# The last 128 rows of a fused kernel's output: indirect scatter, or zeroed, read back and stored plainly

### What is the reference?

```python
def _moe2_ref(x, modality_id, w_gate, modality_bias, w1, w2):
    logits = x @ w_gate + modality_bias[modality_id]        # N=2304, D=512, E=8, F=1024
    e_idx = np.argmax(logits, axis=1)
    ...                                                     # probs = softmax(logits)
    gate_w = probs[np.arange(N), e_idx]
    out = np.zeros((N, D), dtype=np.float32)
    for e in range(E):
        mask = e_idx == e
        h = np.maximum(x[mask] @ w1[e], 0.0)
        out[mask] = gate_w[mask, None] * (h @ w2[e])
    return out
```

### What was edited?

The last 128 rows of the output are no longer scattered. SyncE zeroes them once, early, from a zero tile. When all small experts' scatters and those of blocks 0 to 4 have landed, SyncE reads the 128 rows back into SBUF (`last_rows`), and GpSimd holds back the wide blocks' scatters until they are in. After the last down step VectorE multiplies the product in PSUM by a gate that is zero for tokens of other experts, adds `last_rows`, and SyncE stores the result with one plain DMA and waits for it. GpSimd's last wait is for one scatter fewer.

```diff
@@ solu_sp
+            sp.wait_ge(consts, 3)
+            zeros = slots[:, 0:SUB].unsqueeze(1).to_broadcast([P, DM // SUB, SUB])
+            sp.dma_start(out[T - P:T, :].rearrange("p (b n) -> p b n", n=SUB), zeros).then_inc(out_zeroed, 16)
@@ wide_block_act
-            for tt in range(4):
+            for tt in range(4 if o + 2 < BLOCKS else 3):
@@ wide_block_dve
             if o + 2 < BLOCKS:
                 wide_rest_x(dve, o + 2, 0)
                 wide_rest_x(dve, o + 2, 1)
+                return
+
+            dve.tensor_scalar(last_gate[:, :], tok_rev[:, NT - 1:NT], id_rev, None, ALU.is_equal).then_inc(last_gated, 1)
+            dve.wait_ge(last_gated, 1)
+            dve.tensor_tensor(last_gate[:, :], last_gate[:, :], tok_pair[:, 2 * NT - 1:2 * NT], ALU.mult).then_inc(last_gated, 1)
+            dve.wait_ge(last_gated, 2)
+            dve.wait_ge(last_in, 16)
+            dve.wait_ge(ly_ready, 2 * BLOCKS)
+            dve.scalar_tensor_tensor(out=lead_y[3], in0=lead_y_ps[1][:, :], scalar=last_gate[:, :], in1=last_rows,
+                                     op0=ALU.mult, op1=ALU.add).then_inc(last_out, 1)
@@ solu_pool
+            pool.wait_ge(out_zeroed, 16)
             lead_block_pool(pool, 0)
@@ experts_sp
             entries(sp, load)
+
+            sp.wait_ge(others_done, 1)
+            sp.dma_start(last_rows, out[T - P:T, :]).then_inc(last_in, 16)
+            sp.wait_ge(last_out, 1)
+            sp.dma_start(out[T - P:T, :], lead_y[3]).then_inc(last_stored, 16)
+            sp.wait_ge(last_stored, 16)
@@ experts_pool
+            pool.wait_ge(scattered, 16 * total)
+            pool.wait_ge(lscattered, 32 * ENTRIES_AT)
+            pool.sem_inc(others_done, 1)
+            pool.wait_ge(last_in, 16)
             for o in range(ENTRIES_AT, BLOCKS, 2):
                 wide_block_pool(pool, o)
 
-            pool.wait_ge(scattered, 16 * total)
-            pool.wait_ge(lscattered, 32 * BLOCKS)
+            pool.wait_ge(lscattered, 32 * BLOCKS - 16)
```

More of the change, by code:

```diff
@@ L167, in fused_kernel @@
         lead_rows = sb("lead_rows", NT)
+        last_gate = sb("last_gate", 1)
         tok_row = sb("tok_row", NT)
@@ L215, in fused_kernel @@
         lead_y = [work[:, at_ * DM:(at_ + 1) * DM] for at_ in (4, 5, 0, 1)]
+        last_rows = xT[:, T + DM:T + 2 * DM]
         wide_h_hi, wide_h_lo = w_hi[:, 0:FC * HALF], w_hi[:, FC * HALF:2 * FC * HALF]
@@ L322, in fused_kernel @@
         lscattered = sem("lscattered")
+        out_zeroed = sem("out_zeroed")
+        others_done = sem("others_done")
+        last_in = sem("last_in")
+        last_gated = sem("last_gated")
+        last_out = sem("last_out")
+        last_stored = sem("last_stored")
         w1_in = [[sem(f"w1_in{b}_{part}") for part in range(2)] for b in range(2)]
```

### What did one profiled run look like?

The page is one execution under the profiler, slowest core; times in us unless marked ns, Lnnn a source line. Parts: engine busy times, 40 slices in busy tenths (PEclk is TensorE's granted clock), DMA queues, the critical chain, the costliest instruction groups (busy, mean ns, idle before and its releaser), DMA issues.

```text
span 591.0 us, 10967 instructions
## 1 busy us (share of the span) xinstructions
PE 576.5 (98%) x3609; PEld 460.2 (78%) x3610; DVE 299.0 (51%) x690; ACT 227.3 (38%) x709; POOL 145.1 (25%) x170
## 2 busy tenths in 40 slices
PE   8999999999999999999999999998999999999995
PEld 4777777768887888888888878997989545888883
DVE  4888888686665866566665613358112112220200
ACT  4888988742333333434434322211122201221210
POOL 6776767530100001422233000010001111011011
PEclk9999999999999999999999999999999999999999
DMA  9777678100000160000000000000951370001001
GB/s 196 180 172 198 172 179 186 49 1 19 36 18 19 65 256 18 35 18 18 18 21 33 18 19 1 34 36 27 406 189 35 124 239 25 1 19 51 1 24 43
DMA packets 68878, 47.24 MB, mean 80 GB/s; under 512 B 54744, under 2 KB 56760, under 8 KB 68848
## 3 DMA queue, kind: packets, MB, share of 16 engines
q1 hardware_dynamic: 64560, 40.49, 23.7%
q0 software_dynamic: 1920, 5.77, 2.7%
q10 hardware_dynamic: 2368, 0.59, 0.6%
HBM read 37.40 MB, written 9.96 MB: 80 GB/s over the span
## 4 chain that ended last, share of the span: by engine, by line
PE 94%; DVE 2%; DMA 2%; issue 1%; ACT 0%; ACTq 0%; POOL 0%; POOLq 0%; DVEq 0%
PE pair L616 17%; PE bank L616 17%; PE pair L1031 10%; PE bank L1046 9%; PE bank L1157 7%; PE pair L1145 6%; PE pair L753 5%; PE bank L781 4%; PE bank L764 4%; PE pair L735 4%; PE pair L1231 3%; PE pair L1824 2%; PE pair L1802 2%; PE pair L749 2%; PE bank L1251 1%; DMA arena<-in_k 1%
## 5 line engine op out<-in xcount | busy, mean ns | idle before, releaser
L616 PE MATMUL pair<-w_hi,wide_x 128*128 128x512 f32 x288 | 98.1, 399 | 0.0
L616 PE MATMUL bank<-w_hi,wide_x 128*128 128x512 f32 x288 | 92.0, 390 | 0.0
L616 PEld LDWEIGHTS bank<-w_hi,wide_x 128*128 128x128 f32 x288 | 54.0, 188 | 12.9 <-issue 1.7
L1102 POOL DMA_INDIRECT out<-work,lead_sidx x18 | 18.0, 1002 | 186.9 <-ACT work L1201 79.7
L616 PEld LDWEIGHTS pair<-w_hi,wide_x 128*128 128x128 f32 x288 | 54.1, 188 | 11.2 <-issue 0.3
L1701 POOL TENSOR_TENSOR rstd<-ln_small 128x1 f32 (+1 forms) x18 | 16.8, 931 | 175.0 <-DVE ln_small L684 175.0
L1031 PE MATMUL pair<-wide_x,lead_hi 128*128 128x256 f32 x320 | 58.2, 284 | 0.0
L616 PE MATMUL pair<-w_lo,wide_x 128*128 128x512 f32 x144 | 56.1, 389 | 0.0
L616 PE MATMUL bank<-w_lo,wide_x 128*128 128x512 f32 x144 | 56.0, 389 | 0.0
L1031 PEld LDWEIGHTS pair<-wide_x,lead_hi 128*128 128x128 f32 x320 | 50.1, 192 | 0.3
L1031 PE MATMUL pair<-wide_x,lead_lo 128*128 128x256 f32 x160 | 45.3, 283 | 0.0
(11 more groups left out here) (245 smaller groups left out, 1149.0 us busy)
## 6 DMA issues: line engine op xcount, KB each, us to landing
entry<-in_moe_w SPq DMA_DIRECT2D x12, 1024.0 KB, 9.3
arena<-in_q SPq DMA_DIRECT2D x32, 144.0 KB, 2.8
x_dram<-work SPq DMA_DIRECT2D x18, 256.0 KB, 2.0
arena<-in_moe_w SPq DMA_DIRECT2D x8, 512.0 KB, 7.5
arena<-in_k SPq DMA_DIRECT2D x28, 144.0 KB, 3.1
arena<-in_v SPq DMA_DIRECT2D x16, 144.0 KB, 2.3
work<-in_v SPq DMA_DIRECT2D x16, 135.0 KB
arena<-in_moe_w_in SPq DMA_DIRECT2D x8, 256.0 KB, 3.1
```

The source lines that it names most:

```text
L616: ins = pe.matmul(ps[:, cols], a, b, start=first and n == 1, stop=last and n == 3 * len(lhs))
```

### How fast was the old version?

| what | value |
|---|---|
| median of three runs | 592.49 us |
| the profiled execution's own time | 592.75 us |
| its span, first to last instruction | 591.0 us |
| granted TensorE clock, mean | 0.995 of full speed |
| PE busy | 576.5 us (98%) |
| DVE busy | 299.0 us (51%) |
| ACT busy | 227.3 us (38%) |
| POOL busy | 145.1 us (25%) |
| PE's share of the chain that ended last | 94% |

### Faster or slower?

New time over old: 0.9936, so faster.

| | before | after |
|---|---|---|
| median of 22 runs each, taken side by side | 593.88 us | 590.16 us |
| lowest to highest | 590.89 to 598.05 | 587.51 to 593.09 |
| the profiled execution's own time | 592.75 us | 590.42 us |
| its span | 591.0 us | 588.2 us |
| its last matmul ends at | 583.64 us | 584.81 us |

The ratio of the times is 0.9936 (95% interval 0.9917 to 0.9955): 0.64% faster, which is 3.8 us of 593.9. The two medians also differ by 3.7 us. The interval of the ratio is wide for so small a change: 2.7 to 4.9 us.

The account below looks back on a forecast made before the run. TensorE was taken to bound the kernel nearly everywhere; landing at 583.7 + 0.7 + 0.1 + 2.0 = 586.5 us instead of 587.9 or 588.9 gains 1.4 to 2.4 us, middle 1.9. Forecast 590.7 us, range 589.4 to 592.2.

Parts of the forecast that it names:

- The bound and the place: Whole kernel: TensorE bounds it nearly everywhere, its work is untouched; only the 7.3 us behind its last matmul can change.
- The terms up to the landing: After the last matmul: 0.7 us VectorE, 0.1 us wake, 2.0 us store; landing at 586.5 instead of 587.9 or 588.9 us.
- The middle of 1.9 us: Middle of the forecast gain of 1.4 to 2.4 us from earlier landing at the kernel's end, or 0.3%.
- VectorE's take: Last step, product out of PSUM: VectorE takes 691 ns, matching ScalarE's 0.70 us.
- SyncE's start: Before the last plain store: SyncE, already waiting, is allowed 0.1 us to wake.
- closing work "which I leave as it is": End of the span, behind the last landing: remaining 2 to 3 us, taken as unchanged.
- What was said to be off the path: Additions before the tail: read of some 2 us fits between scatters, small zeroing precedes SoLU stores, gate operations run beside TensorE.
- The strongest way to slower: At the end, SyncE or VectorE fetches late straight-line code, up to 3.1 us each: 596.8 us; slower by over 0.5%: 0.05.
- Within 0.5%: Whole kernel's time changes by at most 0.5%, chance 0.83; faster by over 0.5% (below 589.5 us) had 0.12.

### Why the prediction had the way right and the gain too small

**The outcome and its main cause.** The kernel became 0.64% faster (ratio 0.9936, interval 0.9917 to 0.9955). The gain is in the stretch between the last matmul's end and the end of the span, here called the tail, which fell from 7.32 to 3.37 us. The larger part, 2.59 us, lies behind the landing of the last rows: before, GpSimd waited for that landing and only then began its closing drain of 2.17 us; after, SyncE waits, and GpSimd's drain is over long before. With the changed kernel and one line added, so that GpSimd waits for the last store too, the tail was 5.77 us and the ratio 0.9971: that wait alone takes 2.40 us of tail back. About 0.5 us of the shorter tail is lost again between span and device time (2.28 us after the change, 1.78 before, in the median), for a reason that no run shows.

**The bound and the place: right.** The prediction said that TensorE's work is untouched and only the tail can change. The tail's difference of 3.95 us, less the 0.5 us outside the span, is 3.45 us; the ratio says 3.8 us of 593.9, with an interval of 2.7 to 4.9.

**The terms up to the landing: right, at the low end.** The prediction put landing at 2.8 us behind the last matmul, against 4.2 or 5.2 before. Measured were 2.98 and 4.34, a gain of 1.36 us where 1.4 to 2.4 were forecast. It had left open whether the scatter's "2.7 us to landing" counts from the start or the end of its row; it counts from the start of the scatter's row (585.24 + 2.73 = 587.97, when GpSimd's wait ended). The middle of 1.9 us had averaged in the wrong reading. VectorE's take was set equal to ScalarE's and costs 0.17 us more: with the last product taken out by ScalarE, and without the zeroing, the read and the add, the tail was 3.20 us, and 0.11 us of that is a separate wait instruction, since the tail was 3.26 us with VectorE left a single wait. SyncE's start was given 0.1 us and took 0.03, and its store landed in 2.05 us for 2.0.

**The step that failed: the closing work "which I leave as it is".** The prediction saw that 2 to 3 us lay between landing and end, and took them for something that any last transfer has behind it. They belong to the engine that waits: 2.98 us behind the landing before the change, of which 2.17 are GpSimd's drain and 0.40 the gap ahead of it, and 0.39 us after. This term was taken as unchanged, and it gave 2.59 us, more than the whole predicted gain of 1.9 us. The sum of the measured terms is 1.36 + 2.59 = 3.95 us. With the scatter kept and only the last wait moved to SyncE, the kernel before became faster too (ratio 0.997, 0.9958 to 0.9982), by 1.40 us of tail; so neither the plain store nor the added rows are needed for that part. The rest, 1.21 us, needs GpSimd not to issue the last transfer either: its drain waits for its own open transfers and ended 1.02 us behind the landing in three kernels, the one with a copy added that took 8.2 us to land included.

The Trainium skill, in "VectorE: DVE Perf Modes", section "The DRAIN you can't avoid", says that the drains of the runtime's preamble and postamble take a constant 12 ns or so on all five engines. The drains here stand under lines of the kernel itself, so they may not be the ones it means. Taken for them all the same, it would leave next to nothing to gain behind the landing. The trace agrees for SyncE's closing drain (13 ns) and disagrees for GpSimd's (1.96 to 2.17 us with no transfer open, 3.4 us and more with one); the measurement decides.

**What was said to be off the path: right.** With the zeroing, the read of the 128 rows, the hold on GpSimd's scatters and the gate operations added to the kernel before, and nothing else, the ratio was 0.9999 (0.9987 to 1.0012). After the change the read was issued at 501.63 us and landed in 2.7 us (some 2 were forecast); the first scatter that it holds back came at 526.56 us. The zeroing, issued at 114.4 us, landed in 3.9 us.

**The strongest way to slower did not come.** Late code fetches of up to 3.1 us each on SyncE or VectorE were feared; VectorE's last operation started 0.15 us behind the matmul, and SyncE's store 0.03 us behind VectorE.

**The gain's size against the forecast.** The median of 590.16 us lies in the range of 589.4 to 592.2 us, near the forecast of 590.7, but the kernel before measured 593.88 us beside it and not 592.49 us (in two other comparisons it was 592.59 and 592.80): the predicted gain of 0.3% was half of the measured one. That the time came out so near is luck: a base 1.4 us too low and a gain too small by 1.8 to 1.9 us nearly cancelled. (592.5 less the middle of 1.9 is also 590.6, not the 590.7 that was written.) "Within 0.5%" had the chance 0.83, and the ratio's middle is outside it, though its interval (0.45% to 0.83% faster) still reaches in.

**The plain store's own part.** The same plain store issued by GpSimd instead of SyncE landed 0.94 us later (3.92 us behind the last matmul against 2.98): 0.61 us in the start and 0.33 us in the landing. Against the scatter it still gained 0.42 us to the landing, though VectorE's later take stands against it. The Trainium skill, in "DMA: Bandwidth & Descriptors", section "Anatomy of one DMA — SWDGE (gpsimd) path", gives about 2.0 us plus the bytes at 436 GB/s for one DMA from GpSimd; an estimate from it for 262,144 bytes is 2.6 us. The trace agrees within 0.2 us: 2.4 us for the plain store and 2.7 us for the scatter from GpSimd. SyncE's store, for which that figure is not given, took 2.0 us.

### What carries over to other kernels?

Ask at the end of a kernel not only when the last bytes land but which engine waits for them, and what that engine still has to do: here GpSimd as the last waiter cost 2.4 us of tail, some 2.0 us of device time, that SyncE as the last waiter did not. Let GpSimd finish early, with its transfers landed, and give the last transfer and its wait to SyncE. For changes of a few us in a kernel whose executions scatter by more, measure the stretch itself (here: last matmul to end) in the trace beside the whole time; the tails put every kernel's ratio inside its interval, while single spans mislead: the changed kernel and the one in which GpSimd waits again both had a span of 588.2 us. But check the stretch against the device time, too: here 0.5 us of the gain was outside what the trace shows.

### What did the runs show of the hardware that I had not expected?

- GpSimd's closing drain takes 1.96 to 2.17 us with nothing of its own open, and otherwise ends 1.02 us behind the landing of its last transfer (three kernels, landings at 3.92, 4.32 and 11.85 us behind the last matmul). An early drain, at the start of the program, takes 0.17 us.
- SyncE's and ScalarE's drains do not wait for a transfer that the engine has just issued: they took 0.13 and 0.15 us, and the transfers landed 2.3 and 1.2 us behind their ends.
- In every kernel that ends with GpSimd's drain there is also a gap of 0.4 us on GpSimd's sequencer, ahead of the drain in two kernels and behind it in five. Its cause is open.
- The device time exceeds the span by 1.71 to 1.90 us where GpSimd's drain ends the kernel and by 2.20 to 2.32 us where it does not.
- An operation of VectorE that waited for three semaphores was preceded by a separate wait instruction and started 0.15 us behind the matmul that released it, against 0.04 us with one semaphore.
- The same code is granted half the TensorE clock for 3.4 us in some executions, near 110 or between 410 and 419 us. With one such stretch the last matmul came about 1.7 us later, with two (and another 1.8 us of idle time ahead of the first) about 5 us. This is most of the scatter between the profiled executions; those of before and after had one such stretch each.
